# FFN weights loaded whole into the buffers of their low parts, split outside the recurrence's VectorE stream; expert weights loaded earlier

**Trace summary.** How to read it: one execution, slowest core, us unless ns; L and a number is a source line. 1 busy time by engine, 2 the same in 40 slices (tenths; PEclk the granted TensorE clock), 3 DMA queues, 4 the chain that set the end, 5 groups by cost and what they waited for, 6 DMA issues and landing times.

```text
span 779.4 us, 17058 instructions
## 1 busy us (share of the span) xinstructions
PE 723.8 (93%) x6922; PEld 669.9 (86%) x6922; DVE 439.7 (56%) x1056; ACT 364.7 (47%) x838; POOL 150.3 (19%) x175
## 2 busy tenths in 40 slices
PE   4988988885989999999999999989999999999998
PEld 3776767775977999998889999977999998889998
DVE  6889988893867622256664222666622256764221
ACT  4687787873566411235652212566411245652210
POOL 4667776772001100000110000001100000110000
PEclk8799999998999999999999999999999999999999
DMA  6666768756000200000010000000100000000000
GB/s 163 193 151 146 199 155 225 161 99 145 1 1 1 62 21 12 11 21 1 1 41 23 21 21 6 16 1 2 61 21 11 11 21 1 2 1 3 19 22 20
DMA packets 102207, 40.83 MB, mean 52 GB/s; under 512 B 86000, under 2 KB 101488, under 8 KB 102128
## 3 DMA queue, kind: packets, MB, share of 16 engines
q1 hardware_dynamic: 101856, 38.55, 19.4%
q0 software_dynamic: 272, 1.18, 0.6%
HBM read 30.19 MB, written 9.54 MB: 51 GB/s over the span
## 4 chain that ended last, share of the span: by engine, by line
PE 69%; DVE 13%; ACT 7%; issue 5%; SPq 2%; DMA 2%; DVEq 0%; POOL 0%; ACTq 0%; POOLq 0%
PE sc_ps L1472 20%; PE tp L1594 19%; PE sc_ps L1609 5%; PE tp L1501 4%; PE mx_ps L1515 4%; PE tp L1472 3%; DVE suf L1003 3%; PE mx_ps L1472 3%; DVE grow L1022 3%; PE sc_ps L1484 2%; PE mx_ps L1609 2%; ACT pr L889 1%; PE sc_ps L1486 1%; DVE at L1046 1%; DVE carry L1059 1%
## 5 line engine op out<-in xcount | busy, mean ns | idle before, releaser
L977 ACT ACTIVATE hT_hi<-sc_ps 128x256 fp32r<-128x256 f32 x144 | 54.8, 383 | 192.5 <-PE sc_ps L1472 192.5
L1472 PE MATMUL sc_ps<-aT_hi,w_hi 128*128 128x256 f32 x432 | 123.1, 285 | 0.0
L1472 PE MATMUL sc_ps<-aT_hi,w_lo 128*128 128x256 f32 x432 | 122.2, 283 | 0.0
L1472 PE MATMUL sc_ps<-aT_lo,w_hi 128*128 128x256 f32 x432 | 122.2, 283 | 0.0
L1317 DVE SCALAR_TENSOR_TENSOR hT_lo<-sc_ps,hT_hi 128x256 fp32r<-128x256 f32 x144 | 60.7, 424 | 71.9 <-ACT hT_hi L977 71.3
L1594 PE MATMUL tp<-w_hi,hT_hi 128*128 128x384 f32 x288 | 97.2, 338 | 0.0
L1594 PE MATMUL tp<-w_hi,hT_lo 128*128 128x384 f32 x288 | 96.8, 336 | 0.0
L1594 PE MATMUL tp<-w_lo,hT_hi 128*128 128x384 f32 x288 | 96.7, 336 | 0.0
L763 POOL TENSOR_TENSOR spread<-coef,gate 128x256 f32<-128x256 f32 x24 | 14.2, 612 | 365.1 <-issue 325.5
L1472 PEld LDWEIGHTS sc_ps<-aT_lo,w_hi 128*128 128x128 f32 x432 | 82.2, 190 | 0.0
L1472 PEld LDWEIGHTS sc_ps<-aT_hi,w_lo 128*128 128x128 f32 x432 | 82.2, 190 | 0.0
(11 more groups left out here) (185 smaller groups left out, 1694.2 us busy)
## 6 DMA issues: line engine op xcount, KB each, us to landing
nat_w<-in_w SPq DMA_DIRECT2D x16, 288.0 KB, 3.7
nat_k<-in_k SPq DMA_DIRECT2D x16, 288.0 KB, 3.9
nat_r<-in_r SPq DMA_DIRECT2D x16, 288.0 KB, 4.8
vc<-in_v SPq DMA_DIRECT2D x32, 144.0 KB, 3.9
stage<-in_moe_w_ch SPq DMA_DIRECT2D x6, 768.0 KB, 6.4
x_scratch<-ystage SPq DMA_DIRECT2D x16, 288.0 KB, 5.0
out<-ost SPq DMA_DIRECT2D x24, 192.0 KB, 1.9
xs<-x_scratch SPq DMA_DIRECT2D x3, 1152.0 KB, 5.8
```

Of the source, the lines that this page charges most:

```text
L977: nc.scalar.activation(hT_hi[:, n % FT, :], sc_ps[:, n % 4 // 2, n % 2, 0:TF], ACT.Relu).then_inc(h_hi, 1)
L1472: last = pe.matmul(o, a, c, start=(i == 0), stop=(i == len(ops) - 1), skip_group_check=True)
```

**Old kernel.**

| | before |
|---|---|
| median of 3 runs | 780.11 us (779.93 to 785.02) |
| the profiled execution | 780.96 us |
| its span in the profile | 779.4 us |
| busy: TensorE, VectorE, ScalarE, GpSimd | 723.8, 439.7, 364.7, 150.3 us |
| VectorE busy, 60 to 160 us | 18.43, 18.28, 18.00, 17.26, 17.55 us of each 20 us |
| TensorE busy, 180 to 200 us | 12.43 us of 20 us, granted clock 0.83 |
| bytes moved by DMA | 40.83 MB |

**Reference program.**

```python
# 1. recurrence, per batch and head
for t in range(S):
    cur = einsum('bhd,bhe->bhde', u[None] * kt, vt)
    y[:, :, t] = einsum('bhd,bhde->bhe', rt, state + cur)
    state = wt[:, :, :, None] * state + einsum('bhd,bhe->bhde', kt, vt)
x = y.transpose(0, 2, 1, 3).reshape(B, S, H * D)
# 2. attention of every expert, mixed by top-2 gates
for e in range(E):
    scores = scale * (x @ wq[e]) @ (x @ wk[e]).transpose(0, 2, 1)   # causal
    ye = softmax(scores) @ (x @ wv[e]) @ wo[e]
    out += gate[..., e] * ye
# 3. layer norm, FFN, residual
xn = (x - mu) / sqrt(var + 1e-06) * g_ln
out = x + maximum(xn @ w_ch1, 0.0) @ w_ch2
```

**Modification.** w1_raw and w2_raw take the same memory as w1_lo and w2_lo. The loads of w_ch1 go there in turns 1, 5 and 9, and w_ch2 is loaded whole after the turns. The high parts of w_ch1 are made on ScalarE in turns 4 to 12, and those of w_ch2 in rounds 2 to 10 of the first batch. All low parts of these two are made in place on GpSimd. The stage buffers hold only expert weights, loaded in turns 3 and 7. GpSimd's second triangle of a unit moves to the end of the unit's own turn.

```diff
+        w1_raw = sb("w1_raw", [P, KT, F], on=raw)
+        w2_raw = sb("w2_raw", [P, FT, DM], on=raw)
+        raw.close()
         w1_lo = sb("w1_lo", [P, KT, F], F32R)
...
             def load_expert(n):
-                sp.wait_ge(stage_lo, max(IN_LOOP, IN_LOOP + n - 1))
-                sp.wait_ge(w2_split, IN_LOOP)
+                if n == 2:
+                    sp.wait_ge(stage_lo, 1)
...
+            EXPERTS_AT = 3, 7
             def turn(un, b, i):
                 load_sums(un, i)
                 if inner(un) and i == 1:
-                    sp.wait_ge(stage_lo, b * CUTS)
-                    sp.wait_ge(w2_split, b * CUTS)
-                    sp.dma_start(stage[:, 0, 0:F], w_ch1[bass.ds(b * P, P), :]).then_inc(stage_in[0], 16)
-                    sp.dma_start(stage[:, 1, 0:FG * DM].rearrange("p (t n) -> p t n", n=DM),
-                                 w_ch2[bass.ds(b * (FG * P), FG * P), :].rearrange("(t p) n -> p t n", p=P)
-                                 ).then_inc(stage_in[1], 16)
+                    sp.dma_start(w1_raw[:, b, :], w_ch1[bass.ds(b * P, P), :]).then_inc(raw_in[0], 16)
+                if un in EXPERTS_AT:
+                    load_expert(EXPERTS_AT.index(un))
...
-                if not inner(un) and i == 1:
-                    load_expert(0)
-                    load_expert(1)
 
             turns(sp, turn)
             load_expert(2)
+            sp.wait_ge(x_first, 16)
+            sp.dma_start(w2_raw[:, :, :], w_ch2.rearrange("(t p) n -> p t n", p=P)).then_inc(raw_in[1], 16)
...
# GpSimd
+            def low(n, b, part):
+
+                here, hi, lo = ffn_piece(b, n, part)
+                pool.wait_ge(raw_hi[n], b * CUTS + part + 1)
+                if n == 0:
+                    pool.tensor_tensor(here, here, gain[:, b:b + 1].to_broadcast([P, CUT]),
+                                       ALU.mult).then_inc(raw_scaled, 1)
+                    pool.wait_ge(raw_scaled, b * CUTS + part + 1)
+                pool.tensor_tensor(lo, here, hi.bitcast(F32), ALU.subtract).then_inc(raw_lo[n], 1)
...
             def turn(un, b, i):
                 if i >= 1:
-                    triangles(un - 1, i - 1, 1)
                     diagonal(un - 1, b, i - 1)
                 if exists(un + 1):
                     diagonal_sums(un + 1, b, i + 1)
                     triangles(un, i, 0)
                     keys(un + 1, i + 1)
-                if inner(un) and i >= 2:
-                    low(ffn_piece(b, 1, i - 2), b * (2 * CUTS) + (i - 2) * 2 + 1)
+                    triangles(un, i, 1)
...
+            LOW_AT = {1: range(5), 3: range(5, IN_LOOP)}
...
+            for b in range(KT):
+                for part in range(CUTS):
+                    low(0, b, part)
...
                     pool.tensor_tensor(rstd[:, par], vare[:, par], power[:, :], ALU.pow).then_inc(rstd_ok, 1)
+                    if b == 0 and slot in LOW_AT:
+                        for n in LOW_AT[slot]:
+                            low(1, *divmod(n, CUTS))
...
# ScalarE, in the turns
-                if inner(un) and i >= 2:
-                    for j in range(2):
-                        high(ffn_piece(b, j, i - 2), j, b + 1)
+                if RAW_HIGH_1 <= un < RAW_HIGH_1 + IN_LOOP:
+                    raw_high(0, *divmod(un - RAW_HIGH_1, CUTS))
...
# ScalarE, in the rounds
+                    if b == 0 and HIGH_AT <= rd < HIGH_AT + IN_LOOP:
+                        raw_high(1, *divmod(rd - HIGH_AT, CUTS))
...
# VectorE, in the turns
-                if inner(un) and i >= 2:
-                    low(ffn_piece(b, 0, i - 2), b * (2 * CUTS) + (i - 2) * 2)
...
# TensorE
+                if b == 0:
+                    pe.wait_ge(raw_lo[0], IN_LOOP)
...
+                    if b == 0 and m == 0:
+                        pe.wait_ge(raw_lo[1], IN_LOOP)
                     ffn_out(b, 2 * m, range(FT))
```

More of the change, by code:

```diff
@@ L81, in build @@
         w1_hi = sb("w1_hi", [P, KT, F], F32R)
+        w2_hi = sb("w2_hi", [P, FT, DM], F32R)
+        raw = ExitStack()
+        w1_raw = sb("w1_raw", [P, KT, F], on=raw)
+        w2_raw = sb("w2_raw", [P, FT, DM], on=raw)
+        raw.close()
         w1_lo = sb("w1_lo", [P, KT, F], F32R)
-        w2_hi = sb("w2_hi", [P, FT, DM], F32R)
         w2_lo = sb("w2_lo", [P, FT, DM], F32R)
@@ L210, in build @@
         khn_ok = sem("khn_ok")
-        w2_split = sem("w2_split")
+        raw_in = [sem("raw_in0"), sem("raw_in1")]
+        raw_scaled = sem("raw_scaled")
+        raw_hi = [sem("raw_hi0"), sem("raw_hi1")]
+        raw_lo = [sem("raw_lo0"), sem("raw_lo1")]
         suf_ok = sem("suf_ok")
@@ L294, in build @@
         IN_LOOP = CUTS * (B - 1)
-        NP = IN_LOOP + 3
         def ffn_piece(b, n, part):
-            hi, lo = ((w1_hi, w1_lo), (w2_hi, w2_lo))[n]
+            here, hi, lo = ((w1_raw, w1_hi, w1_lo), (w2_raw, w2_hi, w2_lo))[n]
             cols = bass.ds(b * F + part * CUT, CUT)
-            return (stage[:, n, part * CUT:(part + 1) * CUT], hi[:, :, :].rearrange("p t n -> p (t n)")[:, cols],
-                    lo[:, :, :].rearrange("p t n -> p (t n)")[:, cols], None if n else gain[:, bass.ds(b, 1)])
+            return [x[:, :, :].rearrange("p t n -> p (t n)")[:, cols] for x in (here, hi, lo)]
         def expert_piece(n):
@@ L307, in expert_piece @@
             t, c = (KT, KT, EP)[n], (2 * QW, VW, DM)[n]
-            return stage[:, n % 2, 0:t * c].rearrange("p (t n) -> p t n", n=c), hi[:, :, :], lo[:, :, :], None
+            return stage[:, n % 2, 0:t * c].rearrange("p (t n) -> p t n", n=c), hi[:, :, :], lo[:, :, :]
         def expert_loads(n):
@@ L326, in landed @@
         def landed(n):
-            return B - 1 + sum(len(expert_loads(m)) for m in range(n % 2, n + 1, 2))
+            return sum(len(expert_loads(m)) for m in range(n % 2, n + 1, 2))
         PREP = 3
@@ L825, in states, with high, raw_high @@
                                          scale=whole[:, i % HP, c:c + 1]).then_inc(state_ok, 1)
[L827 to L832, removed]
-                else:
-                    nc.scalar.activation(hi, staged, ACT.Copy, scale=scale).then_inc(stage_hi, 1)
+            def high(n):
+                staged, hi, _ = expert_piece(n)
+                act.wait_ge(stage_in[n % 2], 16 * landed(n))
+                nc.scalar.activation(hi, staged, ACT.Copy).then_inc(stage_hi, 1)
+            def raw_high(n, b, part):
+                here, hi, _ = ffn_piece(b, n, part)
+                act.wait_ge(raw_in[n], 16 if n else 16 * b + 16)
+                if n == 0:
+                    nc.scalar.activation(hi, here, ACT.Copy, scale=gain[:, b:b + 1]).then_inc(raw_hi[n], 1)
+                else:
+                    nc.scalar.activation(hi, here, ACT.Copy).then_inc(raw_hi[n], 1)
+            RAW_HIGH_1, HIGH_AT = 4, 2
+            assert RAW_HIGH_1 + IN_LOOP < NU and HIGH_AT + IN_LOOP < ROUNDS
             for j in range(PREP):
@@ L864, in turn @@
                         padded(b, j, i + 2)
-                if inner(un) and i >= 2:
-                    for j in range(2):
-                        high(ffn_piece(b, j, i - 2), j, b + 1)
+                if RAW_HIGH_1 <= un < RAW_HIGH_1 + IN_LOOP:
+                    raw_high(0, *divmod(un - RAW_HIGH_1, CUTS))
                 if not inner(un) and i == HP - 2:
-                    high(expert_piece(0), 0, landed(0))
+                    high(0)
             turns(act, turn)
@@ L873, in _ @@
             states(NU - 1, HP - 1)
-            high(expert_piece(1), 1, landed(1))
+            high(1)
             def p_out(b, rd):
@@ L984, in _ @@
             xt_out(0)
-            high(expert_piece(2), 2, landed(2))
+            high(2)
             sequences(walk)
@@ L1073, in stage_free, with low @@
                 dve.wait_ge(y_stored[i % 2], (b * (HP // 2) + i // 2) * 16)
-            def low(piece, n):
-                staged, hi, lo, scale = piece
+            def low(n):
+                staged, hi, lo = expert_piece(n)
                 dve.wait_ge(stage_hi, n + 1)
[L1078 to L1082, removed]
+                dve.tensor_tensor(lo, staged, hi.bitcast(F32), ALU.subtract).then_inc(stage_lo, 1)
             def in_range():
@@ L1326, in _ @@
             y_half(NU - 1, HP - 1, 0)
-            low(expert_piece(0), 2 * IN_LOOP)
+            low(0)
             y_half(NU - 1, HP - 1, 1)
@@ L1330, in _ @@
             for n in (1, 2):
-                low(expert_piece(n), 2 * IN_LOOP + n)
+                low(n)
             sequences(walk)
@@ L1616, in walk @@
                 pe.wait_ge(o_ok, b * NC)
-                pe.wait_ge(stage_lo, NP)
+                pe.wait_ge(stage_lo, 3)
                 for tt in range(NC):
@@ L1666, in _ @@
             x_turned(0, range(KT))
-            pe.wait_ge(stage_lo, IN_LOOP + 1)
-            pe.wait_ge(w2_split, IN_LOOP)
+            pe.wait_ge(stage_lo, 1)
             sequences(walk)
```

**Forecast.** VectorE was taken to set the length of the recurrence's sixteen turns, up to about 183 us. The terms summed as 780.1 - 13 - 5.5 + 1 + 2 + 0.5 = 765.1 us, range 759 to 772 us.

**Outcome.** Run time went up by 1.4%.

| | before | after |
|---|---|---|
| median of 4 runs | 780.62 us (779.93 to 785.02) | 793.09 us (789.63 to 795.48) |
| ratio to the kernel before | | 1.0144, 95% interval 1.009 to 1.0198 |
| the profiled execution | 780.96 us, span 779.4 us | 789.63 us, span 788.1 us |

The change makes the kernel slower by 1.4%, about 12 us by the medians. What the other executions spent more isn't in a trace.

What follows compares the result with a forecast made beforehand.

Steps and rivals of the forecast that it cites:

- GpSimd's 18 operations are free because GpSimd is idle: First batch's attention: 18 of GpSimd's 27 operations, about 1.32 us each, run where it has nothing else to do; nothing charged.
- GpSimd's nine operations cost 0.5 us: First batch's attention: the other nine GpSimd operations run between layer norm steps; 0.5 us charged by estimate.
- The way to a slower kernel that the prediction named: GpSimd's nine splits and ScalarE's nine copies on attention's path, two turns stalled 4 us each: 787 us; slower by over 1%: 0.02.
- Nine turns shorter by 1.45 us, 13 us in all: Recurrence: nine turns lose VectorE's subtraction and its wait for ScalarE's high part, 1.45 us each, a gain of 13 us.
- The expert loads in turns 3 and 7 cost 1 us: Recurrence: issuing expert loads in turns 3 and 7 holds back the next turns' loads, perhaps 1 us in all.
- 5.5 us at the end of the recurrence: End of the recurrence: with expert loads moved earlier, most of the last vdiag's 6.12 us wait for adiag goes, gaining 5.5 us.
- ScalarE's nine copies in the rounds cost 2 us: First batch's attention: ScalarE gets nine copies of 0.62 us, of which some 2 us show, as it often waits for TensorE.

**Why the prediction was wrong.**

The prediction was 765 us, faster by 2%; the kernel took 793.1 us against 780.6 us, ratio 1.0144 (1.009 to 1.0198).

The main cause is when GpSimd does the splits. The prediction charged nothing for the 18 operations on w_ch1, since GpSimd has nothing else to do then, and 0.5 us for the nine on w_ch2. They cost 9.1 and 8.5 us in the profiled run. With the splits of w_ch1 alone left out the kernel took 782.8 us, with those of w_ch2 alone left out 783.0 us, and with all of them kept, but started after the first projections and placed behind the spreads (the products of gates and coefficients on GpSimd, which TensorE waits for), 774.1 us, 1.06% under the kernel before (ratio 0.9894, 0.9861 to 0.9927). Even that is 9 us over the 765 us: there the turns of the recurrence gave 3.3 us, where 13 us less 1 us were forecast.

Step by step:

- GpSimd's 18 operations are free because GpSimd is idle: this step failed. That engine's own free time was the wrong thing to look at. They run beside VectorE's splits and copies that read only SBUF, in a stretch where VectorE has almost no slack (in the kernel before it never stood there for more than 0.22 us); a copy of k_hi went from 0.355 us to as much as 1.414 us, wvg_lo from 0.96 to 1.85 us. VectorE fell behind, TensorE waited 6.13 us for it, and its granted clock was 0.64 in the 10 us around and after the end of the wait, where a product took 0.52 and not 0.34 us. Without these operations the copies took at most 0.357 us, and the stretch from the first product for v to the first transposed attention probabilities took 9.48 us, not 18.56 us.
- GpSimd's nine operations cost 0.5 us: this failed too, by mis-reading the order. They stand as blocks of 6.3 and 5.1 us between a step of the layer norm (rstd) and a spread, where GpSimd's idle time before was 2.4 and 1.5 us. That idle time could be read from the kernel before. TensorE waited 2.92 and 2.41 us for the spreads, and its granted clock was 0.66 from 246 to 251 us, behind the first of these waits. The attention rounds took 51.30 us; with the blocks left out they took 42.97 us, before 42.76 us. The 0.5 us was an estimate without a row.
- The way to a slower kernel that the prediction named had these blocks on the path, but it priced only the nine, at 11.9 us, together with ScalarE's copies at 5.6 us and stalls of 8 us, and came to 787 us. It was the way nearest to what happened, with a chance of 0.02 for everything slower by over 1%, and it left out the hold on VectorE.
- Nine turns shorter by 1.45 us, 13 us in all: the mechanism was right. Turns without a piece took 9.34 us. With the expert loads put back to turn 13, the stretch from the first to the last unit was 11.6 us shorter than before (157.34 to 145.75 us).
- The expert loads in turns 3 and 7 cost 1 us: mis-sized, they cost 6.9 us (152.69 against 145.75 us).
- 5.5 us at the end of the recurrence: the size came out in the profile of the changed kernel (5.6 us), but by luck, for the step behind it failed. The prediction let the last small load (adiag, 6 KB, which GpSimd's last product of the recurrence waits for) stand in SyncE's queue behind the ten expert loads. It read this from a load issued at 172.53 us, which belongs to the unit before. The last one was issued at 179.82 us, when the expert loads had landed (the last of them at 175.73 us), and 1.33 us after the load of xs, 1152 KB. In the four profiles in which it was issued 0.56 us or more after that load, the product began 6.7 to 7.4 us later; in the two in which it was issued at most 0.22 us after it or just ahead of it, 3.8 and 4.25 us later. With the expert loads in turns 3 and 7 both happened: with w_ch1's or w_ch2's splits left out, this end took 10.66 and 11.14 us, not 6.87 us (before: 12.49 us), and in the first of them TensorE waited 4.15 us there. Why the small load is late behind the large one stays open.
- ScalarE's nine copies in the rounds cost 2 us: too much. With them in and w_ch2's splits out, the attention rounds took 0.2 us more than before.
- Not in the sum: 1.9 us between the end of the first batch's attention rounds and the second batch's FFN. The splits of w_ch2 also bring this: without them it is 0.35 us (149.26 against 148.91 us). Behind TensorE's second wait for a spread the granted clock is 0.66 from 267 to 272 us; without these splits it is 1.00 in the 5 us at the same place (261 to 266 us).

The sum by stretches, from the profiled runs: 779.4 + 0.4 (start) - 4.65 (turns) - 5.6 (end of the recurrence) - 0.7 (first projections) + 9.1 (v to the first transposed probabilities) + 8.5 (attention rounds) + 1.9 (to the second batch's FFN) - 0.3 (the rest) = 788.1 us.

**What to carry to other kernels.**

Work given to an idle engine is not free: before it is placed, look at what its neighbour does in the same stretch and from which memory it reads, and at how long the idle time ahead of the next instruction that others wait for really is. A block of work goes behind the instruction that others wait for, not ahead of it. With the same 27 operations on GpSimd the change made this kernel 1.4% slower in one order and 1.06% faster in another. And before a wait for a transfer is put down to a queue, look up when that very transfer was issued and what was still under way then.

**What was not expected of the hardware.**

- VectorE's copy of 64x384 from SBUF to SBUF took 0.355 us alone and up to 1.414 us beside GpSimd's subtractions of 128x512 (1.28 us), while its subtraction with one input in PSUM stayed at 0.555 us. GpSimd was held up in turn: its multiplication took 1.75 instead of 1.05 us, its subtraction 1.91 instead of 1.28 us.
- In a wait of TensorE of 6.13 us the granted clock fell to its lower level (0.50 from 203 to 213 us), and the wait was followed by some 6 us (206.9 to 213.2 us) in which a product of 260 columns took 0.42 us, not 0.28 us.
- A load of 6 KB took 6.7 to 7.4 us from its issue to the start of the instruction that waited for it when it was issued 0.56 to 2.94 us behind a load of 1152 KB, and 3.8 and 4.25 us when it was issued at most 0.22 us behind that load or just ahead of it.
